# Two PSUM copies go ahead of an exponential in ScalarE's order of an attention stage

### Which function is being tuned?

```
q_d, k_d, v_d = mean over groups of 4 positions
out_d = softmax(scale * q_d @ k_d.T) @ v_d          # 144 x 144
out_up = repeat(out_d, 4)
scores = where(|i - j| < 4, scale * q @ k.T, -1e9)
out_local = softmax(scores) @ v
x = out_up + out_local                              # to 2304 x 512
h = x @ w_in;  y = (h * cos(h)) @ w_out             # 512 -> 2048 -> 512
out = gate * relu(y @ w1[e]) @ w2[e]                # e = argmax of 8 experts
```

### What does the change do?

In iteration i, ScalarE's two copies of the transposed local probabilities of pair i stand ahead of the local exponential of pair i + 1, instead of behind it. No instruction is added or removed and no wait is altered; only the order in ScalarE's program is another. The copies of k's turns and all that follows stay where they were.

```
                 if i + 2 < PAIR_ALL:
                     turn_copy(i + 2, 0)
                     turn_copy(i + 2, 1)
-                if 0 <= i + 1 < PAIR_ALL:
-                    exp_local(i + 1)
                 if i >= 0:
                     pT_copy(i, 0)
                     pT_copy(i, 1)
+                if 0 <= i + 1 < PAIR_ALL:
+                    exp_local(i + 1)
                 if i + 2 < PAIR_ALL:
                     turn_copy(i + 2, 2)
                     turn_copy(i + 2, 3)
```

### What did one profiled run look like?

How to read it: one execution, slowest core, us unless ns; L and a number is a source line. 1 busy time by engine, 2 the same in 40 slices (tenths; PEclk the granted TensorE clock), 3 DMA queues, 4 the chain that set the end, 5 groups by cost and what they waited for, 6 DMA issues and landing times.

```text
span 1009.1 us, 16491 instructions
## 1 busy us (share of the span) xinstructions
PE 879.5 (87%) x5833; PEld 747.2 (74%) x5834; DVE 563.1 (56%) x846; ACT 388.0 (38%) x670; POOL 340.0 (34%) x445
## 2 busy tenths in 40 slices
PE   3877778768999999999999999980499999999996
PEld 2665656556788988988989979960388888888885
DVE  1666666657665664665665665639255255255521
ACT  3444443434344343343343343323145245245521
POOL 4655455614333333333332332415111211112221
PEclk9866666769999999999999999985599999999999
DMA  6654554202000000000000002033263364254211
GB/s 151 153 134 127 140 139 106 69 18 91 1 1 32 1 1 31 0 0 31 0 0 31 0 23 92 1 115 104 83 209 123 115 208 138 102 202 152 89 40 39
DMA packets 90557, 77.97 MB, mean 77 GB/s; under 512 B 65550, under 2 KB 70158, under 8 KB 90512
## 3 DMA queue, kind: packets, MB, share of 16 engines
q1 hardware_dynamic: 83504, 57.97, 19.5%
q0 software_dynamic: 3680, 11.02, 3.2%
q10 hardware_dynamic: 3328, 8.39, 2.5%
HBM read 67.91 MB, written 10.49 MB: 78 GB/s over the span
## 4 chain that ended last, share of the span: by engine, by line
PE 71%; DVE 14%; ACT 6%; issue 4%; DMA 1%; SPq 1%; POOL 1%; ACTq 0%; DVEq 0%; POOLq 0%
PE psum L1199 16%; PE psum L1213 15%; PE psum L1293 12%; PE psum L1310 12%; PE psum L1153 2%; DVE angle L914 2%; PE psum L1302 2%; PE psum L1116 2%; PE psum L1228 2%; PE psum L1137 2%; DVE probs L842 1%; ACT probsT L674 1%; DVE max_l L839 1%; DVE angle L911 1%; DVE turns L909 1%
## 5 line engine op out<-in xcount | busy, mean ns | idle before, releaser
L1199 PE MATMUL psum<-x_hi,w_in 128*128 128x384 f32 x768 | 218.5, 345 | 9.8 <-DVE turns L917 8.7
L1213 PE MATMUL psum<-w_out,g_hi 128*128 128x512 f32 x576 | 182.0, 397 | 9.3 <-ACT x L733 6.3
L1199 PEld LDWEIGHTS psum<-x_hi,w_in 128*128 128x128 f32 x768 | 142.4, 190 | 19.7 <-DVE turns L917 13.9
L565 POOL TENSOR_SCALAR g_hi<-turns 128x384 fp32r<-128x384 f32 x96 | 53.5, 558 | 288.5 <-DVE turns L917 286.1
L721 ACT ACTIVATE angle<-angle 128x384 f32<-128x384 f32 x96 | 50.4, 525 | 256.9 <-DVE angle L914 256.9
L1199 PE MATMUL psum<-x_lo,w_in 128*128 128x384 f32 x384 | 130.7, 340 | 0.0
L1213 PEld LDWEIGHTS psum<-w_out,g_hi 128*128 128x128 f32 x576 | 106.3, 188 | 30.6 <-ACT x L733 6.1
L917 DVE TENSOR_TENSOR turns<-angle,psum 128x384 f32<-128x384 f32 x96 | 53.2, 555 | 120.3 <-ACT angle L723 120.3
L1293 PE MATMUL psum<-w,xg_hi 128*128 128x512 f32 x352 | 113.8, 405 | 1.4 <-DVE xg_lo L1032 1.4
L1310 PE MATMUL psum<-w,hT_hi 128*128 128x512 f32 x352 | 114.0, 405 | 0.0
L1213 PE MATMUL psum<-w_out,g_lo 128*128 128x512 f32 x288 | 113.8, 395 | 0.0
(11 more groups left out here) (154 smaller groups left out, 1346.3 us busy)
## 6 DMA issues: line engine op xcount, KB each, us to landing
raw_e<-in_moe_w_dram SPq DMA_DIRECT2D x64, 512.0 KB, 6.1
v_win<-in_v_dram SPq DMA_DIRECT2D x192, 28.0 KB
q_nat<-in_q_dram SPq DMA_DIRECT2D x32, 144.0 KB, 3.1
k_nat<-in_k_dram SPq DMA_DIRECT2D x32, 144.0 KB, 3.2
v_grp<-in_v_dram SPq DMA_DIRECT2D x32, 144.0 KB
x_rows<-x SPq DMA_DIRECT2D x18, 256.0 KB, 2.0
raw<-in_moe_w_in_dram ACTq DMA_DIRECT2D x8, 512.0 KB, 3.7
raw<-in_moe_w_out_dram ACTq DMA_DIRECT2D x8, 512.0 KB, 3.5
```

Of the source, the lines that this page charges most:

```text
L565: pool.tensor_scalar(g_hi[r][:, :], turns[r][:, :], 1.0, 1.0, ALU.mult, ALU.mult).then_inc(ghi_done, 1)
L1199: ins = pe.matmul(ps_h[r][:, 0:BT], w_in[:, a, k, cut], x[:, k, :], start=k == 0 and a == 0 and x is x_hi, stop=k == KC - 1 and a == 1)
L1213: ins = pe.matmul(ps_acc[t][:, :], g[r][:, cut], w_out[:, f, a, :], start=f == 0 and g is g_hi and a == 0, stop=f == FC - 1 and g is g_lo)
```

### How fast was the old version?

| | us |
|---|---|
| median of three runs | 1009.35 |
| lowest, highest | 1007.31, 1009.55 |
| the profiled execution | 1010.8 |
| its span on the core | 1009.1 |
| PE busy in the span | 879.5 (87%) |
| DVE busy | 563.1 (56%) |
| ACT busy | 388.0 (38%) |
| POOL busy | 340.0 (34%) |

### Faster or slower?

New time over old: 0.9751, so faster.

| | before | after |
|---|---|---|
| median, us | 1008.33 (4 runs) | 982.64 (4 runs) |
| lowest, highest | 1005.46, 1009.55 | 981.76, 984.38 |
| the profiled execution | 1010.8 | 981.76 |
| its span | 1009.1 | 980.0 |
| max_l of pair 2 to max_d of pair 16 | 181.3 | 154.5 |

The ratio is 0.9751 with a 95% interval of 0.9724 to 0.9779. The forecast was 985, with 973 to 998 around it; the medians differ by 25.7 us, the sum had given 24.5.

The account below looks back on a forecast made before the run. TensorE's transposes L1137 waited 41.9 us for ScalarE's copies, held behind the exponential. Periods of 12.3, 88.8 (eight) and 51.0 (five) plus 4.7 gave 156.8 against 181.3 us, 24.5 less: 985 us, forecast 978 to 991, range with rivals 973 to 998.

Parts of the forecast that it names:

- effect 1: Attention stage: ScalarE's copies run in its idle time, so TensorE's transposes L1137 could start 2.8 us sooner in a cycle.
- effect 2: ScalarE's local exponential must now wait for the copies: 0 us in periods with a split, 0.3 us as the other end.
- fourth rival: Slower: late L540 delays the copies, so exponential, sum_l and reciprocal slip; 5 us slower, 1014 us; chance 0.05.
- effect 3: VectorE is late next: max_d gains 2.54 us, not 2.8; VectorE's own cycle is 10.53 us, 8.95 without the split.
- effect 4: GpSimd's L546 comes near L1137's path; exclusion with VectorE's L825 could delay its end by 1.2 us, giving 11.1 us periods.
- I0: The end of VectorE's reciprocal in a cycle, 3.89 us after max_l, from which later times are counted.
- loop over two cycles: VectorE and GpSimd's L546 bound each other across successive pairs: period 11.1 us with a split, 9.7 without.
- The sum: From max_l of pair 2 to max_d of pair 16: 156.8 us against 181.3 before, 24.5 us less.
- The five: The five attention periods without a weight piece to split, put at TensorE's low-clock cycle, 10.2 us each, 51.0 us together.
- first rival: TensorE's clock rises, so VectorE bounds every attention period: 35.3 us less, 974 us; chance 0.14.
- second rival: VectorE's L825 and L861 both stand behind GpSimd's v_half: only 14.1 us less, 995 us; chance 0.16.
- The third: Another wait, such as a late q, k or v load, takes the place at once: within 3 us of 1009; chance 0.05.

Follow-up runs that it names:

- e1: Kernel before with only the first of the two copies put ahead of the exponential, the second left behind it: 1000.48 us, ratio 0.9915.
- e2: Changed kernel with GpSimd's L546 moved ahead of the v sums L527 and L530: 974.35 us, ratio 0.9656.
- e8: The changed kernel itself, unaltered, run again on the chip of the later runs: 982.71 us, ratio 0.9744.
- e3: Changed kernel with GpSimd computing v_half (L527) twice for each pair: 995.03 us, ratio 0.9859.

### Why was the prediction right, point by point?

**The copies (effect 1).** L1137 was held by them, and with the second one out early that wait is gone. e1 shows that half of the edit brings what its one copy is worth, plus a share that goes with the clock and the exclusion.

**The new wait of the exponential (effect 2).** Costed at nothing where there is a split, 0.3 us at the other end. The exponential was never released by a copy in a large way; at 148.84 us in the kernel after it started 0.07 us after the end of probs. The fourth rival, slower, had no part.

**VectorE next (effect 3).** Right, with one term too large: from the end of the reciprocal to max_d I took 0.83 us (0.04 + 0.79). Where the copy probs_dT waits for nothing it starts before the reciprocal's end and takes 0.69; the stretch is 0.52 us. VectorE's cycle came out as 10.28 us in e2 and not 10.53.

**GpSimd on the path (effect 4).** Right in kind and nearly in size. The end of L546 was put at I0 + 8.7 with the exclusion; measured are 8.42 us (87.79 to 96.21) and 8.55 (98.13 to 106.68). The loop over two cycles gave a mean of 11.1 us, and it was (10.35 + 11.34)/2 = 10.85. Behind that mean two terms differ. From L1137 to max_d the prediction took 3.82 us, the row at the low clock. In the long cycles it was 3.85 us three times (L1137 1.18 us) and 3.15 once (0.69 us). And L861 was put at nothing in the forecast, though it stood 0.24 us behind v_half in the former and 0.94 in the latter. So a quicker TensorE did not shorten the period: as soon as max_d is more than about 1.1 us after the reciprocal, L861 is issued behind v_half and can't end before it. (The 1.1 is an estimate: v_half starts 4.17 us after the reciprocal, 87.79 to 91.96, and L861 is issued 3.08 us after max_d, 99.42 to 102.50.) The wait for L546 makes max_d that late; e8's pair 10, at 0.97 us, escapes it. The long period is thus a matter of both, and that the mean came near 11.1 is in part luck. e2 takes the alternation away and e3 lengthens it, but neither changes one of the two alone.

**The sum.** First period 12.3 us, measured 11.75 (28.75 to 40.50); eight at 11.1, measured 10.85; five at 10.2, measured 10.01 on average; last stretch 4.7, measured 5.9, since L1137 of that pair waited for L546 too. Together 156.8 against 154.5. In the eight the mis-sized terms are those just named; the VectorE term above stands in the sum only in the last stretch.

The five were right by luck. Their 10.2 was TensorE's own cycle at the low clock, and no such period is seen. They run 8.70, 11.02, 8.74, 11.94 and 9.66 us: the short ones near VectorE's own 8.95, the two long ones with L1137 after a wait of 2.8 us for L546 and 3.8 us from there to max_d. The 11.94 also holds L883 on VectorE (1.00 us at 166.77), which the sum left out. It is the loop again, which the prediction had put at 9.7 and under TensorE's cycle.

The first rival came in part. It gave the clock a rise almost throughout; the clock rose from 0.68 to 0.71 in the periods with a split and from 0.67 to 0.79 in the others. How much of the 2.3 us is the clock's was not separated. The second profile of the same kernel (e8) has 152.0 us where the first has 154.5, so 2.5 us is also what two executions can differ by. Whether transposes count for the clock, the rule of the Trainium skill (TensorE: Matmul & The Clock Gate, Part 4) that spoke against this rival, no run here tells.

**The second rival,** exclusions worth half the gain, did not come in that size. Its ingredient did: L861 stood behind v_half, but only in every second cycle and at most 0.94 us. **The third,** another wait in the copies' place that takes the whole gain, did not come: the new wait, for L546, is 25.7 us, but it ends sooner than the copies did, and the forecast had it.

**What is not the change's.** The two profiled spans differ by 29.1 us, of which 26.9 lie before max_d of pair 16 (210.15 and 183.24). Of the rest, 1.8 us are a shorter wait in the routing stage (ScalarE's wait for scratch, 9.0 us before and 7.2 after). It is 7.0 to 9.1 us in the other runs, also where nothing behind the attention differs, so it goes with the run. The medians, 25.7 us apart, are the better measure.

### What carries over to other kernels?

In an engine that works in its own order, put what other engines wait for ahead of what must itself wait, where its operand is ready sooner; cost it by going round the whole cycle with each engine's next wait, since the second latest releaser (here L546) decides the gain. Look also at what a small instruction is issued behind: here an addition of 0.17 us, issued 0.20 us behind a GpSimd operation of 1.28 us, took 1.11. A loop over two cycles pays half of a stall in each, and shows as alternating periods. After each step ask for the new bound: here copies, then GpSimd's order, then VectorE's cycle, then SP's issues, and the merged loads were worth nothing in the kernel before and 12 us at the end.

### What was not expected of the hardware?

The exclusion between VectorE and GpSimd was seen to hold also for GpSimd as the one that stands: L546 took 2.11 us instead of 1.14, vd 1.59 instead of 0.73. It holds for a small VectorE addition too: L861 took 0.17 us when issued 0.13 us ahead of v_half (e8) and 1.11 when issued 0.20 us behind it. The copy probs_dT from PSUM took 0.75 us after a wait and 0.69 without one. Issuing a load of 28 KB held SP for about 0.43 us (five in 2.17), and one of 70 KB for the same (two in 0.87): the number of issues filled SP's queue more than their size. A load of 144 KB held it for 0.62 us (two in 1.24).
